# Three low weight halves one period later, squares of k on ScalarE, the low half of q ahead of the masked product

**Profile.** The page is one execution under the profiler, slowest core; times in us unless marked ns, Lnnn a source line. Parts: engine busy times, 40 slices in busy tenths (PEclk is TensorE's granted clock), DMA queues, the critical chain, the costliest instruction groups (busy, mean ns, idle before and its releaser), DMA issues.

```text
span 2176.7 us, 58693 instructions
## 1 busy us (share of the span) xinstructions
PE 2111.4 (97%) x25270; PEld 1600.7 (74%) x25270; DVE 1585.1 (73%) x3323; ACT 1004.5 (46%) x1894; POOL 702.6 (32%) x639
## 2 busy tenths in 40 slices
PE   4799999999999999999999999999999999999999
PEld 3688888888888776677776667777666777666776
DVE  7987787878775367777777777777777777777666
ACT  4666666666665444333344433334433334443333
POOL 5144434444422423243322321332332232232112
PEclk9899999999999999999999999999999999999999
DMA  4211111111000200000000000000000000000000
GB/s 126 61 25 21 24 21 24 24 25 25 17 17 2 88 2 30 1 30 30 1 30 30 1 30 30 1 1 30 30 1 30 30 1 30 30 1 1 30 30 30
DMA packets 92834, 54.21 MB, mean 25 GB/s; under 512 B 75776, under 2 KB 89088, under 8 KB 92192
## 3 DMA queue, kind: packets, MB, share of 16 engines
q1 hardware_dynamic: 88672, 43.95, 7.3%
q10 hardware_dynamic: 3904, 6.50, 0.9%
HBM read 45.72 MB, written 4.72 MB: 23 GB/s over the span
## 4 chain that ended last, share of the span: by engine, by line
PE 83%; DVE 7%; POOL 4%; ACT 3%; issue 3%; DVEq 0%; POOLq 0%
PE pC L819 17%; PE pM L809 16%; PE pA L819 9%; PE pM L732 8%; PE pZ L809 8%; PE pP L809 8%; PE pM L718 5%; PE pX L819 4%; PE pP L540 2%; PE pC L512 1%; POOL norm L944 1%; PE pX L563 1%; PE pZ L567 1%; POOL mid L965 1%; DVE a L1390 1%
## 5 line engine op out<-in xcount | busy, mean ns | idle before, releaser
L1039 POOL TENSOR_TENSOR mid<-s,mid 128x1024 f16<-128x1024 f32 x144 | 306.3, 2127 | 972.0 <-ACT mid L1284 972.0
L819 PE MATMUL pC<-wop,mid 128*128 128x192 f16 x4608 | 396.5, 246 | 0.0
L809 PE MATMUL pM<-x,wop 128*128 128x512 f16 x1728 | 388.6, 379 | 0.0
L819 PEld LDWEIGHTS pC<-wop,mid 128*128 128x128 f16 x4608 | 381.8, 98 | 0.0
L809 PEld LDWEIGHTS pM<-x,wop 128*128 128x128 f16 x1728 | 169.0, 98 | 203.6
L1273 ACT ACTIVATE h<-pP 128x512 f32<-128x512 f32 x96 | 57.3, 597 | 500.1 <-PE pP L809 500.1
L1284 ACT ACTIVATE mid<-s 128x1024 f16<-128x1024 f32 x192 | 203.0, 1057 | 141.9 <-DVE s L1689 140.4
L965 POOL TENSOR_TENSOR mid<-g,mid 128x256 f16<-128x256 f32 x192 | 155.1, 812 | 250.1 <-ACT mid L1167 249.2
L718 PE MATMUL pM<-x,mid 128*128 128x256 f16 x1728 | 206.9, 274 | 6.0 <-DVE g L1497 5.9
L819 PE MATMUL pA<-wop,mid 128*128 128x192 f16 x2304 | 205.8, 246 | 2.0 <-DVE mid L1667 2.0
L819 PEld LDWEIGHTS pA<-wop,mid 128*128 128x128 f16 x2304 | 192.0, 98 | 14.4 <-DVE mid L1667 4.0
(11 more groups left out here) (234 smaller groups left out, 3589.2 us busy)
## 6 DMA issues: line engine op xcount, KB each, us to landing
stage<-in_moe_w SPq DMA_DIRECT2D x15, 1536.0 KB, 6.6
x<-in_q SPq DMA_DIRECT2D x24, 192.0 KB, 2.7
v_in<-in_v SPq DMA_DIRECT2D x24, 192.0 KB, 2.7
out<-mid SPq DMA_DIRECT2D x12, 384.0 KB, 2.4
k_in<-in_k SPq DMA_DIRECT2D x23, 192.0 KB, 3.6
x<-in_moe_w_in ACTq DMA_DIRECT2D x1, 3072.0 KB, 11.5
x<-in_moe_w_out ACTq DMA_DIRECT2D x1, 3072.0 KB, 12.9
wop<-in_moe_w SPq DMA_DIRECT2D x1, 1536.0 KB, 10.3
```

What stands on the lines that cost most here:

```text
L809: ins = pe.matmul(dst[:, :], a, b, start=kd == 0 and m_ == 0, stop=kd == KD - 1 and m_ == 2)
L819: ins = pe.matmul(bank_[:, i * DH:(i + 1) * DH], a, b, start=start and i == 0 and j == js[0] and m_ == 0, stop=stop and i == 1 and j == js ...
L1039: nc.gpsimd.tensor_tensor(aop[:, 1, S1:, j, :], s32[:, g % 2, :, :], aop[:, 0, S1:, j, :], ALU.subtract).then_inc(s_s_lo, 1)
```

**Old kernel.**

| | before |
|---|---|
| median of 3 runs | 2178.77 us |
| the profiled execution | 2178.42 us |
| its span | 2176.7 us |
| TensorE busy | 2111.4 us (97%) |
| VectorE busy | 1585.1 us (73%) |
| ScalarE busy | 1004.5 us (46%) |
| GpSimd busy | 702.6 us (32%) |
| TensorE busy in 70 to 95 us | 16.93 of 25 us |
| VectorE busy in 70 to 95 us | 24.18 of 25 us |
| TensorE busy in 400 to 700 us | 295.23 of 300 us |

**Reference program.**

```python
# attention: B=4, H=8, S=768, D=48; a delta rule, token by token
k_n = k / (np.linalg.norm(k, axis=-1, keepdims=True) + 1e-06)
for t in range(S):
    y[:, :, t] = einsum('bhd,bhde->bhe', q_t, state)
    v_old = einsum('bhde,bhd->bhe', state, k_t)
    state = state + b_t * einsum('bhd,bhe->bhde', k_t, v_t - v_old)
# dense layer: 3072 tokens, 384 -> 2048 -> 384
h = x @ w_in
x = (h * (1.0 / (1.0 + np.exp(-h)))) @ w_out
# expert layer: 8 experts, 384 -> 1024 -> 384, all of them for each token
P = np.exp(logits - logits.max())        # logits = x @ w_gate
for _ in range(8):
    P /= P.sum(1, keepdims=True) + 1e-09
    P /= P.sum(0, keepdims=True) + 1e-09
    P *= N / E
for e in range(E):
    out += P[:, e:e + 1] * (np.maximum(x @ w1[e], 0.0) @ w2[e])
```

**Change tried.** Weight parts (1, 1), (1, 2) and (1, 3) of the second dense weight move within periods 2 and 3, and (1, 3), (1, 4) and (1, 5) go to period 4; `SPLITS` places ScalarE's high half and VectorE's low half alike. The second product now waits for all parts itself. The squares of k for periods 0 and 2 are made by ScalarE. VectorE makes the first unit's low half of k before it normalises the second unit. In periods from 4 on the low half of q is made at the beginning of slot 5, ahead of the masked product.

```diff
         SPLITS = {(0, 1): (0, 0), (0, 2): (0, 1), (0, 4): (0, 2), (0, 5): (0, 3), (1, 0): (0, 4), (1, 1): (0, 5),
-                  (2, 4): (1, 0), (2, 6): (1, 1), (3, 0): (1, 2), (3, 2): (1, 3), (3, 4): (1, 4), (3, 5): (1, 5)}
+                  (2, 4): (1, 0), (3, 2): (1, 1), (3, 5): (1, 2), (4, 2): (1, 3), (4, 4): (1, 4), (4, 5): (1, 5)}
...
-                            pe.wait_ge(s_m1_lo, 2 * LEV)
+                            pe.wait_ge(s_m1_lo, LEV)
...
+                        if n == 0 and step == 0:
+                            pe.wait_ge(s_m1_lo, 2 * LEV)
...
+            def early_squares(j):
+                act.wait_ge(s_k_loaded[j % 2], 32 * ((j + 1) // 2))
+                nc.scalar.activation(ksq[:, :, :], k_in[:, j % 2, :, 0:D], ACT.Square).then_inc(s_squares, 1)
...
+                    if n in (0, 2) and s == 0:
+                        early_squares(n // UB + 1)
...
+            low_k(first)
             normalise_first(1)
-            low_k(first)
...
                 for s in range(SLOTS):
+                    if l and s == 5 and n >= 4:
+                        low_q(l)
                     if l and s in (0, 2):
                         masked(l, 4 + s // 2)
                     if e and s in (1, 3, 5):
                         masked(e, s // 2 + 1)
...
-                    if l and s == 5:
+                    if l and s == 5 and n < 4:
                         low_q(l)
...
-                    if even and s == 0:
+                    if even and s == 0 and n >= 4:
                         squares(n // UB + 1)
```

**Estimate beforehand.** TensorE is busy for 97% of the span, so time moves only where it waits. The swap's 5 us and the early stage's net 2 us take 2178.8 to 2171.8 us, range 2168 to 2176.

**Outcome.** New time over old: 0.9978, so close to no change.

The changed kernel takes 2174.15 us (median of 20 runs, 2173.0 to 2175.81) beside 2178.88 us (20 runs, 2178.26 to 2179.55) before: a ratio of 0.9978 with a 95% interval of 0.9971 to 0.9985, or 4.7 us less. The profiled execution took 2173.39 us with a span of 2171.7 us.

What follows compares the result with a forecast made beforehand.

Steps and rivals of the forecast that it cites:

- TensorE's nine waits for the low half of q: Paired periods of attention and dense layer: making q's low half before the masked product saves 5.5 us, counted as 5.
- squares and three weight parts off VectorE in periods 2 and 3: Periods 2 and 3, VectorE the chain: squares (0.95 us) and three low parts (about 1.2 us each) leave; 3.5 us counted.
- the squares of period 0: Period 0: taking the squares off VectorE brings nothing, because GpSimd's masks end later than VectorE there.
- three parts in period 4: Period 4 takes three weight parts, two standing before products; cost 1 to 2 us with ScalarE's high halves.
- one of them falls into an idle stretch of VectorE: Period 4: one of the three low weight parts fits into 2.09 us of idle time before 121.40.
- the early stage: Periods 0 to 4, moved squares, weight parts and low half of k: net about 2 us less.
- forecast 7 us: Whole kernel: total gain of swap and early stage, 2178.8 less 7 giving 2171.8 us.
- Forecast of the other side: Period 4's parts delay sigmoids and gates 1.5 us each; odd-period q high-half waits cost 0.4 us ten times; about 2183 us.

**Why the prediction came out as it did.**

A "lead" is how much earlier an event comes than in the kernel before, read from one trace of each. "First gate" is the first gate that VectorE makes in period 4, at 107.86 us before; "slot 4" of a period is the load of the next q, issued there. A weight part is one sixth of a dense weight, and three parts of the second one moved into slots 2, 4 and 5 of period 4.

Main cause: the gain is the swap. With only the low half of q moved ahead of the masked product, the kernel took 2174.16 us beside 2178.66 us, 4.5 us less; with everything of the change but that, 2178.19 us, and the interval of its ratio (0.9989 to 1.0007) holds 1. The whole change took 2174.15 us. The rest is not idle but a balance: the squares on ScalarE and the earlier low half of k bring 1.45 us, and the moved weight parts take about 1.2 us.

**Forecast: TensorE's nine waits for the low half of q go, worth 5.5 us, of which 5 stay.** The mechanism was right, and the size a little high (nine times 0.6 us is also 5.4, not 5.5). In the period at 240 us the low half now starts at 240.19 in front of the masked product at 240.79, and the nine waits (5.7 us) are gone. The masked product's user on TensorE comes behind the query products, so moving it back costs nothing; this too was as forecast. The lead grows by 4.0 to 4.3 us from period 5 to the last q load, and the time with the swap alone falls by 4.5 us. In the even period at 240 us, the query product gains 0.58 us (it starts 1.62 us earlier, where the kernel led by 1.04 us in slot 4), and 0.1 us of that is given back before the next period. In period 4 the swap brings nothing: in the kernel that has all of the change but the moved weight parts, a wait of 0.58 us for the gate takes the place of that for q.

**Forecast: squares and three weight parts off VectorE in periods 2 and 3 bring 3.5 us.** The whole change is 3.45 to 4.01 us ahead at the first gate of period 4, in two traces, and 0.84 us of it was won before period 2 (the load of q in period 1 came at 51.89, before at 52.73). So these two periods brought 2.6 to 3.2 us: right in kind, a little less than forecast.

**Forecast: the squares of period 0 bring nothing, because GpSimd's masks end later.** This step was wrong. GpSimd's masks are the chain there, but VectorE's squares slowed them: a mask operation at 18.97 took 1.32 us beside them, and the same one at 18.99 takes 0.66 us with the squares on ScalarE. Everything after it comes about 0.64 us earlier. The two squares and the earlier low half of k together are worth 1.45 us, the difference between the kernel with swap, squares and the earlier low half of k (2172.71 us) and that with the swap alone (2174.16 us). The earlier low half of k has not been run alone; in the trace it moves nothing that GpSimd waits for.

**Forecast: three parts in period 4 cost 1 to 2 us, one of them falls into an idle stretch of VectorE, and 2 us of the early stage stay.** This is the step that failed most, by its size. The early stage without the swap is worth 0.47 us, not told from nothing. Period 4 takes 3.6 to 3.8 us of the lead, from the first gate to period 5. About 1.0 us goes before slot 4, and about 1.0 us is just what the part at slot 2 takes, the one counted as free. VectorE had idle time for it, but that idle time was a wait for GpSimd, and the low half lengthened what GpSimd did: its product and power took 4.72 to 4.77 us together in place of 3.74 us, so VectorE's work behind them came about 1.0 us later. Another 2.6 to 2.7 us goes at slots 4 and 5. The part at slot 4 stands ahead of the low half of q, and TensorE's wait for that half is 1.2 us, 0.7 before; it takes about 1.1 us by the one trace that has it without the part at slot 5, which leaves about 1.5 us for the latter. There I had counted VectorE's 1.2 us of a low half and had not followed its partner: ScalarE makes the high half ahead of it in its own order, VectorE stands 0.77 us for it, and behind stand a masked product and the gate that frees TensorE's bank. TensorE waits 2.02 us there, where before it did not wait. With one part less in period 4, at slot 5, 0.6 us of this wait is left and the kernel took 2172.73 us.

So moving the parts lost time on balance: with all of them in their old slots and the rest of the change kept, the kernel took 2172.71 us, beside 2174.07 and 2174.15 us with them moved. Against the kernel before timed beside each, that is 5.95 us less and 4.7 us less, so the move costs about 1.2 us. The intervals of the ratios overlap (0.9962 to 0.9983 and 0.9971 to 0.9985), so this rests on the medians and the traces, not on the intervals. Of the forecast 7 us, 4.7 came: about 0.5 us had been counted too much for the swap, and about 1.5 us too much for the early stage. That the total came as near as it did is in part luck: the gain in period 0, which I had put at nothing, paid for part of what period 4 took beyond my count. I had given a chance of 0.79 to a gain of over 0.2%; 0.22% was measured, with an interval from 0.15 to 0.29%, so it lies just at that line.

**Forecast of the other side: the wait for q's high half, now ahead of the masked product in odd periods, costs 0.4 us ten times.** It cost TensorE nothing, though the wait came, and longer than I had put it. VectorE stands 11.8 us for q's high half, nine times up to 1.3 us, between 140 and 640 us, all of it new:

```profile
DVE ql L1495 <- ACT qh L1099: 11.8, 9, 1.3
```

Most of this takes the place of waits that the masked product had there: in the same stretch VectorE's waits for TensorE ahead of masked products fell from 24.6 us in 27 waits to 15.1 us in 18. TensorE meanwhile runs the second dense product, which covers the rest; it has 21 of its matmuls to do before the query products at 213.07:

```profile
210.46 0.69 DVE L1495 SCALAR_TENSOR_TENSOR ql<-pC,qh 128x512 f16<-128x512 f32 x1 [1.31 <-ACT qh L1099]
210.69 2.46 PE L734 MATMUL pM<-mid 128*128 128x256 f16 x21
213.07 0.23 PE L512 MATMUL pC<-qh,kh 48*128 48x128 f16 x2
```

From slot 4 of an odd period to slot 4 of the next, with the odd period's swapped slot 5 between them, the lead did not fall by more than 0.01 us after period 5 (2.54 and 2.53 us for one pair).

**What to carry to other kernels.**

Work moved out of a stage where its engine is the chain is a gain only if the stage that takes it has room on every engine the work needs: follow the producer on the other engine and the first thing the bottleneck engine needs behind it. An idle stretch is not free room if the engine that it waits for is slowed by the work put there, as GpSimd was here. A lead won early can be followed by one event per period in two traces; that shows which part of a change lasts and which is given back. And a swap of two 0.6 us operations, in the order in which the bottleneck engine asks for them, brought more here than all the moving of larger ones, because it repeats.

**What the runs showed of the hardware.**

VectorE and GpSimd can slow each other when their operations meet, and the one that is slowed shows a longer duration rather than idle time. GpSimd in the kernel before, its mask operation at 18.97, and the like ones after it:

```profile
18.97 1.32 POOL L908 TENSOR_TENSOR lmask<-x 64x256 f16<-64x256 f16 x1
20.37 0.66 POOL L910 TENSOR_TENSOR lmask<-lmask,x 64x256 f16<-64x256 f16 x1
```

with VectorE's squares beside it, from 18.82 to 19.77:

```profile
18.82 0.95 DVE L1323 TENSOR_TENSOR ksq<-k_in 128x768 f32<-128x768 f32 x1
```

and GpSimd in the kernel after, where ScalarE has made the squares from 17.68 on, in 0.84 us:

```profile
18.99 0.66 POOL L910 TENSOR_TENSOR lmask<-x 64x256 f16<-64x256 f16 x1
```

The long one ended at 20.29; less its usual 0.66 us, it began its work at 19.63, about when the squares ended. The first of two traces of the whole change has a chain of two: VectorE's low half of a weight part took 1.90 us from 113.29 in place of 1.23 us, beside GpSimd's product of 0.82 us from 113.28, and GpSimd's power took 3.93 us from 114.07 in place of 2.95 us, beside that low half.

```profile
113.29 1.90 DVE L1495 SCALAR_TENSOR_TENSOR mid<-x,mid 128x1024 f16<-128x1024 f32 x1 [0.50 <-ACT mid L1200]
```

```profile
113.28 0.82 POOL L928 TENSOR_TENSOR kb<-k_in,beta_s 128x384 f32<-128x384 f32 x1
114.07 3.93 POOL L946 TENSOR_TENSOR norm<-norm,half 128x16 f32<-128x16 f32 x1
```

In the second trace VectorE's low half started first, by 0.06 us, and kept its 1.23 us; GpSimd's product took 1.85 us, and the power behind it its usual 2.95 us:

```profile
113.84 1.23 DVE L1495 SCALAR_TENSOR_TENSOR mid<-x,mid 128x1024 f16<-128x1024 f32 x1 [0.43 <-ACT mid L1200]
```

```profile
113.90 1.85 POOL L928 TENSOR_TENSOR kb<-k_in,beta_s 128x384 f32<-128x384 f32 x1
115.72 2.95 POOL L946 TENSOR_TENSOR norm<-norm,half 128x16 f32<-128x16 f32 x1
```

Either way GpSimd's two operations took 4.72 and 4.77 us together. In the kernel before, with no low half beside them, they took 3.74 us:

```profile
117.29 0.82 POOL L926 TENSOR_TENSOR kb<-k_in,beta_s 128x384 f32<-128x384 f32 x1
118.08 2.95 POOL L944 TENSOR_TENSOR norm<-norm,half 128x16 f32<-128x16 f32 x1
```

The Trainium skill's page "SBUF — State Buffer", section "Who interferes with whom", states that a VectorE instruction with two SBUF inputs contends with a GpSimd instruction that reads SBUF, and that the shared port pair is an exclusive lock, where issue order decides who blocks. The traces agree: in the first, the power ended at 118.00, and less its usual 2.95 us it began at 115.05, where the low half ended at 115.19; in the second, it was the operation that started second that grew. The same section states that ScalarE never waits on another engine for these ports, and no run here tests that.

TensorE's granted clock in the early periods was not the same from run to run. It was 0.73 over 70 to 95 us both before and after, between the levels 1.2 and 2.4 GHz, but where it stood at 0.50 moved. Over 95 to 100 us it was 0.97 before, 1.00 in one trace of the whole change and 0.50 in the other. In the trace of the kernel with no part at slot 5 of period 4, 18 matmuls of the first dense product in period 4 took 4.01 us, where they took 3.20 us before.

```profile
101.46 4.01 PE L718 MATMUL pM<-x,mid 128*128 128x256 f16 x18
```

```profile
104.32 3.20 PE L718 MATMUL pM<-x,mid 128*128 128x256 f16 x18
```

Two traces of the whole change differed by up to 0.8 us in how far they were ahead of the kernel before, and the moving clock is my reading of why; that was not tested.
